# Idle matrix products between the index products and the second mixture's first tile

**Profile.** How to read it: one execution, slowest core, us unless ns; L and a number is a source line. 1 busy time by engine, 2 the same in 40 slices (tenths; PEclk the granted TensorE clock), 3 DMA queues, 4 the chain that set the end, 5 groups by cost and what they waited for, 6 DMA issues and landing times.

```text
span 991.3 us, 14928 instructions
## 1 busy us (share of the span) xinstructions
PE 925.2 (93%) x5123; PEld 779.6 (79%) x5123; DVE 422.0 (43%) x706; ACT 351.3 (35%) x653; POOL 488.6 (49%) x248
## 2 busy tenths in 40 slices
PE   3999999999999999999999739999999999999994
PEld 1888888898878887788777628888888888888883
DVE  3889999899932232223222461222222222222211
ACT  1778777887832222112111302222222222222210
POOL 1564465544368000000019239896939398894215
PEclk8899999999999999999999859999999999999997
DMA  8655657556463001000021421572323225332419
GB/s 221 167 141 157 161 134 185 128 139 144 135 238 130 1 1 43 1 0 32 12 104 67 159 96 55 153 272 84 130 93 120 104 109 192 107 116 71 122 41 256
DMA packets 47297, 114.52 MB, mean 116 GB/s; under 512 B 5313, under 2 KB 5313, under 8 KB 47233
## 3 DMA queue, kind: packets, MB, share of 16 engines
q1 hardware_dynamic: 36016, 87.92, 29.3%
q0 software_dynamic: 5168, 14.42, 5.7%
q10 hardware_dynamic: 6048, 11.27, 3.0%
HBM read 65.89 MB, written 22.54 MB: 89 GB/s over the span
## 4 chain that ended last, share of the span: by engine, by line
PE 78%; POOL 5%; DMA 4%; DVE 4%; SPq 3%; issue 2%; ACT 2%; POOLq 0%; DVEq 0%; ACTq 0%
PE H L1481 6%; PE H L1482 6%; PE H L1483 6%; PE Y L1502 5%; PE Y L1504 5%; PE Y L1503 5%; PE HP L1332 4%; PE HP L1334 4%; PE HP L1333 4%; PE O L1236 4%; PE PT L1222 4%; PE YP L1352 4%; PE YP L1354 4%; PE YP L1353 4%; DMA KB<-OHK 3%; SPq L415 3%
## 5 line engine op out<-in xcount | busy, mean ns | idle before, releaser
L532 POOL TENSOR_TENSOR W<-RAW,NIL 128x2048 fp32r<-128x2048 f32 (+1 forms) x44 | 145.0, 3294 | 244.4 <-DMA RAW<-in_w_dram 244.3
L573 POOL TENSOR_TENSOR W<-RAW,W 128x2048 fp32r<-128x2048 f32 (+1 forms) x44 | 184.7, 4198 | 3.5
L959 DVE TENSOR_TENSOR HP<-HP,SG 128x512 f32<-128x512 f32 x48 | 33.6, 700 | 166.6 <-ACT SG L754 166.6
L1481 PE MATMUL H<-W,TXH 128*128 x248 | 100.5, 405 | 1.8 <-DVE TXL L1145 1.8
L1502 PE MATMUL Y<-W,THH 128*128 x248 | 100.0, 403 | 2.0 <-DVE THL L1151 2.0
L869 DVE TENSOR_TENSOR PLO<-PT,PHI 128x512 fp32r<-128x512 f32 x144 | 96.6, 685 | 6.8 <-ACT PHI L704 4.3
L821 ACT ACTIVATE THH<-TH 128x512 fp32r<-128x512 f32 x62 | 33.8, 597 | 182.2 <-DVE YSB L1157 175.0
L1482 PE MATMUL H<-W,TXH 128*128 x248 | 97.8, 394 | 0.0
L1483 PE MATMUL H<-W,TXL 128*128 x248 | 97.6, 394 | 0.0
L1504 PE MATMUL Y<-W,THL 128*128 x248 | 97.5, 393 | 0.0
L1503 PE MATMUL Y<-W,THH 128*128 x248 | 97.1, 392 | 0.0
(11 more groups left out here) (218 smaller groups left out, 1894.2 us busy)
## 6 DMA issues: line engine op xcount, KB each, us to landing
RAW<-in_w_dram SPq DMA_DIRECT2D x32, 1024.0 KB, 9.9
result_slots<-ZERO SPq DMA_DIRECT2D x1, 7936.0 KB, 23.3
result_slots<-YSB ACTq DMA_DIRECT2D x31, 256.0 KB, 2.1
RAW<-in_w_in_dram SPq DMA_DIRECT2D x4, 1024.0 KB, 5.9
RAW<-in_w_out_dram SPq DMA_DIRECT2D x4, 1024.0 KB, 6.2
QF<-in_qt_dram SPq DMA_DIRECT2D x8, 384.0 KB, 5.5
KF<-in_kt_dram SPq DMA_DIRECT2D x8, 384.0 KB, 3.1
VF<-in_vt_dram SPq DMA_DIRECT2D x8, 384.0 KB, 5.5
```

What stands on the lines that cost most here:

```text
L532: pool.tensor_tensor(out, src, nil.to_broadcast(shape), ALU.add).then_inc(done, 1)
L573: pool.tensor_tensor(W[:, bass.ds(part + WPART + off, size)], RAW[slot * 2 + which][:, bass.ds(off, size)], W[:, bass.ds(part + off, size) ...
L1481: pe.matmul(hp, TXH[:, d, :], wh, start=(d == 0), stop=False)
```

**Starting point.**

| what | us |
|---|---|
| time, median of 3 runs (lowest to highest) | 993.43 (991.43 to 994.91) |
| the profiled execution's own time | 993.18 |
| span of the profiled execution | 991.3 |
| TensorE busy, of the span | 925.2 (93%) |
| VectorE / ScalarE / GpSimd busy | 422.0 / 351.3 / 488.6 |
| one 512-column product of the first tile in the chain that ended last, at granted clock 0.50 | 0.43 |
| the same at granted clock 1.00 | 0.23 |

**Computes.**

```python
def _moe2_ref(x, w_gate, w_noise, noise, w1, w2):
    logits = x @ w_gate
    noise_scale = np.log1p(np.exp(x @ w_noise))
    noisy_logits = logits + noise_scale * noise
    top2 = np.argpartition(-noisy_logits, 2, axis=1)[:, :2]
    ...                                    # softmax over the two: top2_w
    for e in range(E):
        for k in range(2):
            mask = top2[:, k] == e
            h = np.maximum(x[mask] @ w1[e], 0.0)
            out[mask] += top2_w[mask, k, None] * (h @ w2[e])
```

**Change tried.** Two groups of extra products are put into TensorE's program. Each multiplies a block of OHP (128x128, bf16) by four other blocks of OHP (128x512) and writes H2, which the first tile's products overwrite later. Nothing reads the results. Fourteen stand behind the index products, ahead of the waits for the routing and for the first gathered rows; five stand behind the first tile's transposes, ahead of the wait for its split.

```diff
             last.then_inc(idx_psum, 1)
 
+            def keep_busy(n):
+
+                blocks = BANK // P
+                for i in range(n):
+                    pe.matmul(H2[:, 0:BANK].rearrange("p (t n) -> p t n", n=P), OHP[:, 0, i % NT, :],
+                              OHP[:, 1, i % 3 * blocks:(i % 3 + 1) * blocks, :], start=True, stop=True)
+
+            keep_busy(14)
+
...
             pe.wait_ge(routed, 1)
             x_transposes(0)
+            keep_busy(5)
             step(0, first=True)
```

**Forecast.** A chain over several engines was taken to bound the kernel where the change acts. Transposes 0.5 us and products 2.8 us less, 3.4 us together, lowered to an expected 2.8 us, gave 990.6 us, range 988.9 to 992.8.

**Effect.** The kernel needs nearly the same time, 0.16% less.

The changed kernel took 991.50 us (median of 22 runs, 990.13 to 992.92); the kernel before, run beside it, took 992.55 us (22 runs, 991.43 to 995.79). The ratio is 0.9984, 95% interval 0.9977 to 0.9990: 0.16% or 1.6 us less by the ratio, 1.05 us by the medians. The range that was given holds the time, and it is within 0.3%. The profiled execution took 991.72 us, with a span of 989.8 us.

What follows compares the result with a forecast made beforehand.

Steps and rivals of the forecast that it cites:

- the likeliest case: Whole kernel: time within 0.3% of before, chance 0.51; faster by over 0.3% had 0.45, slower 0.04.
- the 2.8 that the prediction gave: First tile's products: 14 or so run at 0.23 us instead of 0.43, saving 2.8 us if clock returns by 587.
- The transposes: Four transposes of the first gathered rows, 1.09 us before, take 0.5 us less if the clock is back by 587 us.
- A late rise: Clock returning only near 589 us: late fillers behind the index products cost 0.9 us, and about 1.9 us of gain remain.
- TensorE waits only once later on: After the first tile: one later TensorE wait, 2.0 us for VectorE's split, so the gain should reach the end.
- the average gain: Whole kernel: 2.8 us expected instead of 3.4, since the clock may return sooner in other executions of the kernel before.

Runs made afterwards that it cites:

- a second set: The changed kernel and the kernel before, both unchanged, timed again side by side on another chip: changed kernel 991.38 us, ratio 0.9983 (0.9974 to 0.9992).

**Why the prediction was right, and where it was too high.**

Predicted were 990.6 us and 2.8 us less than before, within 0.3% as the likeliest case. Measured were 991.5 us and 1.6 us less by the ratio (0.9984, interval 0.9977 to 0.9990); a second set gave 0.9983. Range and likeliest case hold; the gain was put too high. That the time was missed by only 0.9 us is in part luck: the forecast started from 993.43 us, the median of three runs, and beside the changed kernel the kernel before took 992.55 us, so a start that was 0.9 us too high hid part of the missing gain.

Eight traces were taken: two of each kernel and one of each of four variants. The extra products are called fillers. At the end of the kernel GpSimd issues twelve gathers that collect the result; the tail is the time from the start of the last one's issue to the end of the span. Each trace can be cut into the start of the last index products, the stretch from there to the second tile's transposes, the stretch on to the first of the twelve gathers, and the tail. The last column is the moment at which the clock was back at full (all in us):

| kernel | index products start | to second tile's transposes | to the first late gather | tail | clock back |
|---|---|---|---|---|---|
| before | 582.09 | 17.08 | 361.5 | 10.1 | 596.8 |
| before, second trace | 582.15 | 17.00 | 361.6 | 10.7 | 596.6 |
| 19 fillers of 16 columns | 582.42 | 16.55 | 361.5 | 11.1 | 595.8 |
| 5 fillers behind the transposes | 583.10 | 15.07 | 361.5 | 10.8 | 593.5 |
| the change (14 and 5) | 582.06 | 14.02 | 361.6 | 11.7 | 584.9 |
| the change, second trace | 580.35 | 13.92 | 361.6 | 11.7 | 585.3 |
| 14 fillers behind the index products | 582.03 | 13.88 | 361.6 | 10.9 | 585.1 |
| fillers through all of routing | 582.09 | 13.87 | 361.7 | 10.6 | 568.4 |

- **The main cause of the gain is TensorE's clock at the first tile.** The first tile's products take 599.17 - 590.81 = 8.36 us before, 6.0 of them at half clock, and 596.08 - 590.50 = 5.58 us with the change, all at full clock. That is 2.78 us, the 2.8 that the prediction gave for 14 or so products at 0.23 instead of 0.43 us each. With the fillers cut to 16 columns the clock stayed low until 595.8 us and the time did not fall (ratio 1.0013, 1.0002 to 1.0023): it is the dense work, not the instructions.
- **The transposes.** Expected were 0.5 us less (3.3 together with the 2.8, where the prediction says 3.4). The four took 0.63 us instead of 1.09, but the first tile's products started only 0.3 us sooner (590.50 against 590.81), since the gathered rows landed 0.16 us later in that execution.
- **No delay by the fillers.** A late rise was to cost 0.9 us in the 14 at half clock. In both traces of the changed kernel the clock rose while they ran (584.9 and 585.3 us). They ended at 586.95 us in the first, before the gathered rows came; in the second the transposes began right behind them, 5.95 us behind the start of the index products against 5.86 before, so about 0.1 us late. No trace has the late rise, so its price was not measured. Five alone at half clock took 2.34 us in the wait for the split and delayed the products by 0.04 us.
- **Nothing is lost up to the last gathers.** The prediction expected this since TensorE waits only once later on, 2.0 us. The stretch from the second tile to the first late gather took 361.5 to 361.7 us in all eight traces: the 3.06 us are still there 361 us later.
- **The step that was mis-sized is the average gain.** The prediction took 3.4 us from the one trace and let only 0.6 of it go for a clock that returns sooner in other executions. Both pairs of traces gained nearly all of it up to the last gathers (3.06 and 3.08 us in the stretch), but the timed runs gained 1.6 us (0.9 to 2.3); over all runs, 34 of the changed kernel average 991.28 us and 64 of the kernel before 992.97, 1.7 us apart. So about 1.4 us of what the traces show is not in the average.
- **Why the average is lower is not shown.** One candidate is a clock that comes back sooner in other executions of the kernel before, or later in other executions of the changed one. The 13 of the 64 runs with the same mean granted clock as the two profiled executions (0.970 or less) took 1.04 us longer than the other 51. But that number does not measure the moment at the first tile: 0.007 of it hangs on whether the profile recorded the half clock at 17 to 30 us, while the products there ran at half clock either way, and six runs just above the boundary (0.971 and 0.973) took 994.42 us, longer than the 13 (993.80). Against the first half of the candidate speaks that with TensorE kept busy through all of routing the kernel gained 3.0 us (1.8 to 4.2), about what the traces promise, with the same stretch of 13.87 us. The intervals overlap, and this kernel may save elsewhere.

The Trainium skill, "TensorE: Matmul & The Clock Gate", section "Part 1: The HAM clock gate (the "warmup" mystery)", says that the monitor of TensorE's activity runs freely and does not start anew with a kernel, so that the same kernel gets a different number of slow products in each run. The traces agree in kind: the clock came back 6.0 and 5.7 us behind the first product in the two traces of the kernel before, and 4.6 us behind it with the fillers of 16 columns. How wide the moment spreads over many executions no run here shows.

The other candidate is the tail. The profiled spans differ by only 1.5 us, since the tail took 11.7 us after and 10.1 before; the median time from a late gather's issue to its landing was 7.9 us against 6.7. It took 11.7 us again in the second trace of the change, but 10.6 and 10.9 us in two kernels with fillers whose last gather is issued at the same moment (978.06 and 977.99 us against 978.11), and 11.1 us in one that gained nothing. The gain at the first tile does not cause a long tail; whether the changed program has one more often for another reason, two traces cannot say. Nor do the timed runs separate the whole change (0.9984) from the 14 fillers alone (0.9985) or the five alone (0.9986), and it is left unexplained that the kernel with 16-column fillers was 0.2 to 2.3 us slower than before.

**What to carry to other kernels.**

Where TensorE waits in a chain of other engines, read the granted clock behind the wait, and count what the next products cost at half clock; dense products that end inside the wait win that back. Do not take the average saving from one trace, nor from two: here they promised 3.1 us and the timed runs gave 1.6. Before a mean granted clock is used to sort runs, check in a trace what it is made of, and hold the recorded clock against the spacing of equal products. Then check that the gain reaches the end by comparing a late event of both traces, here the last gather, before blaming or trusting the span.

**What was not expected of the hardware.**

- The clock came back 2.8 us after the start of the last index products (584.9 against 582.06 us) in one execution and 5.0 us after it (585.3 against 580.35 us) in another, of the same kernel.
- The clock fell while TensorE was busy: in the kernel filled through all of routing it fell at 561.5 us, while the 32 small products of the gates (16 columns each) ran, and it was still 0.50 at 563 to 564 us, where the fillers had followed them without a wait.
- The recorded clock can be wrong: in five of the eight traces it is 1.00 at 20 to 25 us, yet the products there start 0.32 us apart, as in the three traces whose record says 0.50; the same products start 0.17 us apart from about 30 us on.
- Once at full clock, TensorE kept it (1.00) through a microsecond without any work, 589 to 590 us, in the kernel with the 14 alone, after 0.13 and 0.55 us of work in the two microseconds ahead of it. The next products (590.66 and 590.89 us) start 0.23 us apart.
